# A windowed mix and a gated feed-forward layer: TensorE without a loop, down parts by token tile, and moved transposes, exponentials and last output

## The diff under test

TensorE's loop over groups 1 to 30, five turns of six groups, becomes straight code. A run no longer finishes one half before the next: it does all its halves for one pair of token tiles (`i` = 0), then for the other (`i` = 1), and it marks banks as left once per run. The banks of the token tiles are renumbered by `place`. In slot 8 the transposes stand between two runs, and the half (5, 1) moves there from slot 9; the two waits in front of the last pair of up matmuls move to the transposes. The last group takes its banks without the shift behind slot 8. Late exponentials go from slot 2 to slot 0 of the same group. The last output is copied, added and stored in two halves of two token tiles.

```diff
 RUNS_IN_SLOT = [
     (((-4, 1), (-3, 0)), ((-3, 1), (-2, 0))),
     (((-2, 1), (-1, 0)), ((-1, 1),)),
     (),
     (((0, 0),),),
...
-    (((k, 1), (k + 1, 0)),) for k in range(8)]
...
+    (((4, 1), (5, 0)), ((5, 1),)),
+    (((6, 0),),),
+    (((6, 1), (7, 0)),),
+    (((7, 1), (8, 0)),),
+]
-MAX_AT, SUB_AT, EXP_AT, SUM_AT, NORM_AT = (0, 9), (0, 10), (1, 2), (1, 7), (2, 3)
+MAX_AT, SUB_AT, EXP_AT, SUM_AT, NORM_AT = (0, 9), (0, 10), (1, 0), (1, 7), (2, 3)
-        def bank(par, j):
-            return (par + j + (j > XT_SLOT)) % 2
+        def bank(par, j, final=False):
+            return (par + j + (j > XT_SLOT and not final)) % 2
+        def place(t):
+            return 2 * (t % 2) + t // 2
...
-                if j == XT_SLOT + 1:
+                if j == XT_SLOT + 1 and not final:
                     pe.wait_ge(hid_done, q)
...
-                if j == XT_SLOT and not final:
-                    pe.wait_ge(conv_steps, (n + 2) * NC)
-                    pe.wait_ge(hid_done, q)
                 both(up_hi[:, 2, :], tail_lo[par], stop=True)
...
             def down(run):
                 for n, j, half, first in run:
                     down_waits(n, j, half, first)
-                    opens = (j, half) == (0, 0)
-                    for i in range(2):
+                for i in range(2):
+                    if any(half == 1 for _, _, half, _ in run):
+                        pe.wait_ge(bank_left, GT * (taken["runs"] - 1) + 2 * (i + 1))
+                        if i == 1 and taken["ended"]:
+                            pe.wait_ge(down_done, taken["ended"])
+                    for at, (n, j, half, first) in enumerate(run):
+                        opens = (j, half) == (0, 0)
                         for low in (False, True) if opens else (True, False):
-                            down_pass(n, j, half, i, low, enters=low != opens, leaves=low == opens)
+                            down_pass(n, j, half, i, low, enters=low != opens, leaves=low == opens,
+                                      leaves_bank=at == len(run) - 1)
+                taken["runs"] += 1
+                n, j, half, _ = run[-1]
+                taken["ended"] = half * (slot(n, j) + 1)
...
                     up(n, j, par, first, final)
-                    if j == XT_SLOT and not final:
-                        transposes(n + 1, 1 - par)
-                    for run in RUNS_IN_SLOT[j]:
+                    for at, run in enumerate(RUNS_IN_SLOT[j]):
+                        if (j, at) == (XT_SLOT, 1) and not final:
+                            pe.wait_ge(conv_steps, (n + 2) * NC)
+                            pe.wait_ge(hid_done, slot(n, j))
+                            transposes(n + 1, 1 - par)
...
-            with nc.Fori(0, (NG - 2) // PE_BODY, engines=[pe.engine], hint_back_edge=True) as it:
-                for i in range(1, PE_BODY + 1):
-                    group(PE_BODY * it + i, i % 2)
+            for n in range(1, NG - 1):
+                group(n, n % 2)
...
+            def copy_last():
+                act.wait_ge(out_copied, NG - 1)
+                for h in range(2):
+                    act.wait_ge(*((tiles_done, 1) if h == 0 else (down_done, slot(NG - 1, MT))))
+                    nc.scalar.copy(out_half[:].rearrange("p (h l d) -> p h l d", h=2, l=2)[:, h],
+                                   down_pairs[:, h, :, D:2 * D]).then_inc(half_copied, 1)
...
+            def add_last(par, stores):
+                dve.wait_ge(out_free[par], 16 * (stores + 1))
+                for h in range(2):
+                    dve.wait_ge(half_copied, NG + h)
+                    nc.vector.tensor_tensor(tiles_at(out_sb[par])[:, h], down_pairs[:, h, :, 0:D],
...
```

More of the change, by code:

```diff
@@ L67 @@
 XT_SLOT = 8
-RUNS_IN_SLOT = [(((-4, 1), (-3, 0)), ((-3, 1), (-2, 0))), (((-2, 1), (-1, 0)), ((-1, 1),)), (), (((0, 0),),)] + [
-    (((k, 1), (k + 1, 0)),) for k in range(8)]
+RUNS_IN_SLOT = [
+    (((-4, 1), (-3, 0)), ((-3, 1), (-2, 0))),
+    (((-2, 1), (-1, 0)), ((-1, 1),)),
+    (),
+    (((0, 0),),),
+    (((0, 1), (1, 0)),),
+    (((1, 1), (2, 0)),),
+    (((2, 1), (3, 0)),),
+    (((3, 1), (4, 0)),),
+    (((4, 1), (5, 0)), ((5, 1),)),
[3 more added lines that the diff above has]
+]
 LAST_RUNS = (((8, 1), (9, 0)), ((9, 1), (10, 0)), ((10, 1), (11, 0)), ((11, 1),))
@@ L106 @@
 DIFF_BANKS = (4, 5, 6, 7, 0, 1)
-PE_BODY = 6
 HALF = P // 2
@@ L171, in build @@
         down_ps = ps[:, 4 * 512:8 * 512].rearrange("p (b c) -> p b c", b=GT)
+        down_pairs = ps[:, 4 * 512:8 * 512].rearrange("p (h l c) -> p h l c", h=2, l=2)
         taps_loaded = [sem(f"taps_loaded{i}") for i in range(3)]
@@ L201, in build @@
         down_done = sem("down_done")
+        tiles_done = sem("tiles_done")
         bank_left = sem("bank_left")
@@ L267, in softmax_tiles, with tiles_at @@
             return w, st, spread
-        def bank(par, j):
-            return (par + j + (j > XT_SLOT)) % 2
+        def bank(par, j, final=False):
+            return (par + j + (j > XT_SLOT and not final)) % 2
+        def place(t):
+            return 2 * (t % 2) + t // 2
+        def tiles_at(tile):
+            return tile[:].rearrange("p (l h d) -> p h l d", l=2, h=2)
         def xt_bank(g, par):
@@ L358, in _ @@
             load_last(NG - 1, 1)
-            for g in range(NG - 4, NG):
+            for g in range(NG - 4, NG - 1):
                 store(g, g % 2, FIRST_GROUP if g + FIRST_GROUP < NG else FIRST_GROUP - NG)
+            last = out_own[:, (FIRST_GROUP - 1) * GX:FIRST_GROUP * GX].rearrange("p (l h d) -> p h l d", l=2, h=2)
+            for h in range(2):
+                sp.wait_ge(out_copied, NG + h)
+                sp.dma_start(last[:, h], tiles_at(out_sb[1])[:, h]).then_inc(out_free[1], 16)
             for i in range(2):
-                sp.wait_ge(out_free[i], 16 + 16 * NG // 2)
+                sp.wait_ge(out_free[i], 16 + 16 * NG // 2 + 16 * i)
         @block.gpsimd
@@ L409, in up @@
                         pe.wait_ge(weights_lo, c)
-                q, b = slot(n, j), bank(par, j)
-                if j == XT_SLOT + 1:
+                q, b = slot(n, j), bank(par, j, final)
+                if j == XT_SLOT + 1 and not final:
                     pe.wait_ge(hid_done, q)
@@ L465, in down_waits, with down_pass @@
                     pe.wait_ge(lo_done, slot(n, j) + 1)
-            def down_pass(n, j, half, i, low, enters, leaves):
+            taken = {"runs": 0, "ended": 0}
+            def down_pass(n, j, half, i, low, enters, leaves, leaves_bank):
                 p = (i + 2 * half + 2 * (j % 2)) % GT
                 part, width = (hid_lo[j % RING], D) if low else (hid_hi[j % RING], 2 * D)
-                if enters and half == 1:
-                    pe.wait_ge(bank_left, GT * slot(n, j) + 2 * (i + 1))
                 for rows, t in ((LOWER, p), (UPPER, (p + 2) % GT)):
-                    last = nc.tensor.matmul(down_ps[:, t, 0:width], part[rows, t * P:(t + 1) * P],
+                    last = nc.tensor.matmul(down_ps[:, place(t), 0:width], part[rows, t * P:(t + 1) * P],
                                             down_w[rows, j, 0:width], start=enters and (j, half) == (0, 0),
                                             stop=leaves and (j, half) == (MT - 1, 1))
[L480 to L483, removed]
+                    closes = leaves and half == 1
+                    if closes and i == 1 and rows == UPPER:
+                        last.then_inc(down_done, 1)
+                    elif closes and (n, j) == (NG - 1, MT - 1) and rows == UPPER:
+                        last.then_inc(tiles_done, 1)
+                    elif leaves and leaves_bank:
+                        last.then_inc(bank_left, 2 if closes and i == 1 else 1)
             def down(run):
@@ L609, in group @@
                         act.wait_ge(hid_done, q - 1)
-                    nc.scalar.activation(silu[j % 2][:], gate_ps[bank(par, j)], ACT.Silu).then_inc(silu_done, 1)
+                    nc.scalar.activation(silu[j % 2][:], gate_ps[bank(par, j, final)], ACT.Silu).then_inc(silu_done, 1)
                     if chunk is not None and (turn, j) == EXP_AT:
@@ L639, in _ @@
             hid_high(NG - 1, MT - 1, guarded=True)
-            copy_half(NG - 1)
+            copy_last()
         @block.vector
@@ L723, in add_out @@
                 dve.wait_ge(out_free[par], 16 * (stores + 1))
-                nc.vector.tensor_tensor(out_sb[par][:].rearrange("p (t d) -> p t d", t=GT),
-                                        down_ps[:, :, 0:D], out_half[:].rearrange("p (t d) -> p t d", t=GT),
+                nc.vector.tensor_tensor(tiles_at(out_sb[par]), down_pairs[:, :, :, 0:D],
+                                        out_half[:].rearrange("p (h l d) -> p h l d", h=2, l=2),
                                         ALU.add).then_inc(out_copied, 1)
+            def add_last(par, stores):
+                dve.wait_ge(out_free[par], 16 * (stores + 1))
+                for h in range(2):
```

(8 more changed lines are left out.)

## What the kernel has to compute

```python
def _attn_ref(x, weight_gen):                 # x (4, 4096, 192), weight_gen (4, 4096, 8, 7)
    w = np.exp(weight_gen - np.max(weight_gen, axis=-1, keepdims=True))
    w = w / (np.sum(w, axis=-1, keepdims=True) + 1e-09)
    x_pad = np.concatenate([np.zeros((B, 6, D)), x], axis=1)
    idx = np.arange(S)[:, None] + np.arange(7)[None, :]
    x_unf = x_pad[:, idx, :].reshape(B, S, 7, 8, 24)
    return np.einsum('bshk,bskhg->bshg', w, x_unf).reshape(B, S, D)

def _moe_ref(x, w_gate, w_val, w_out):        # x (16384, 192), up to 1536, back to 192
    g = x @ w_gate
    silu = g * (1.0 / (1.0 + np.exp(-g)))
    return silu * (x @ w_val) @ w_out
```

## Where the time went without the edit

| | before |
|---|---|
| median of 3 runs | 1297.28 us |
| profiled execution, own time | 1298.25 us |
| its span in the profile | 1296.5 us |
| TensorE matmuls busy | 1269.7 us, 98% |
| TensorE weight loads busy | 1108.8 us, 86% |
| VectorE busy | 976.4 us, 75% |
| ScalarE busy | 642.9 us, 50% |
| TensorE's share of the chain that ended last | 93% |

### One profiled run, no edit

The page is one execution under the profiler, slowest core; times in us unless marked ns, Lnnn a source line. Parts: engine busy times, 40 slices in busy tenths (PEclk is TensorE's granted clock), DMA queues, the critical chain, the costliest instruction groups (busy, mean ns, idle before and its releaser), DMA issues.

```text
span 1296.5 us, 33445 instructions
## 1 busy us (share of the span) xinstructions
PE 1269.7 (98%) x13467; PEld 1108.8 (86%) x13467; DVE 976.4 (75%) x1403; ACT 642.9 (50%) x1133; POOL 6.6 (1%) x14
## 2 busy tenths in 40 slices
PE   5999999999999999999999999999999999999998
PEld 3888888888888888888888888888888888888887
DVE  7977777777787777777788777887787777777743
ACT  6454555534644446545355454555454455544452
POOL 0000000000000000000000000000000000100000
PEclk9999999999999999999999999999999999999999
DMA  9111010111001110101110011101011100110000
GB/s 304 41 44 44 15 43 32 44 44 45 14 32 44 43 45 14 44 32 44 45 43 14 32 45 44 44 18 40 32 44 44 45 14 32 44 44 13 14 14 13
DMA packets 13562, 53.46 MB, mean 41 GB/s; under 512 B 1376, under 2 KB 4704, under 8 KB 13280
## 3 DMA queue, kind: packets, MB, share of 16 engines
q1 hardware_dynamic: 13408, 51.25, 11.5%
HBM read 38.66 MB, written 12.58 MB: 40 GB/s over the span
## 4 chain that ended last, share of the span: by engine, by line
PE 93%; DVE 1%; issue 1%; ACT 0%; DVEq 0%
PE ps L423 57%; PE ps L477 32%; PE ps L424 3%; DVE hid L765 1%; PE ps L394 1%; ACT silu L610 0%; DVE stat L739 0%; DVE out_sb L724 0%; ACT out_half L600 0%; DVE hid_lo L717 0%; DVE attn_main L697 0%; DVE stat L743 0%; DVE attn_tail L698 0%; DVE stat L741 0%; DVEq L764 0%
## 5 line engine op out<-in xcount | busy, mean ns | idle before, releaser
L610 ACT ACTIVATE silu<-ps 128x512 f32<-128x512 f32 x384 | 229.8, 599 | 608.3 <-PE ps L423 608.2
L765 DVE TENSOR_TENSOR hid<-ps,silu 128x512 f32<-128x512 f32 x384 | 264.7, 689 | 295.8 <-PE ps L424 216.0
L477 PE MATMUL ps<-down_w,hid_hi 64*128 64x384 f32 x3072 | 469.1, 356 | 0.0
L477 PE MATMUL ps<-down_w,hid_lo 64*128 64x192 f32 x3072 | 393.5, 252 | 0.0
L477 PEld LDWEIGHTS ps<-down_w,hid_lo 64*128 64x128 f32 x3072 | 293.4, 187 | 16.1
L477 PEld LDWEIGHTS ps<-down_w,hid_hi 64*128 64x128 f32 x3072 | 289.7, 184 | 12.2
L717 DVE TENSOR_TENSOR hid_lo<-hid,hid_hi 128x512 fp32r<-128x512 f32 x384 | 262.0, 682 | 0.1
L593 ACT CAST hid_hi<-hid 128x512 fp32r<-128x512 f32 x384 | 234.9, 612 | 2.0 <-DVE hid L765 1.9
L686 DVE TENSOR_TENSOR prod<-slab,probs 128x768 f32<-128x768 f32 x192 | 182.8, 953 | 3.9
L423 PE MATMUL ps<-xt_hi,up_hi 64*128 64x512 f32 x384 | 155.4, 405 | 9.7 <-DVE hid L765 8.6
L424 PE MATMUL ps<-xt_hi,up_hi 64*128 64x512 f32 x384 | 155.5, 405 | 0.0
(11 more groups left out here) (86 smaller groups left out, 2656.3 us busy)
## 6 DMA issues: line engine op xcount, KB each, us to landing
slab<-in_x SPq DMA_DIRECT2D x29, 960.0 KB
out<-out_sb SPq DMA_DIRECT2D x32, 384.0 KB, 2.3
probs<-in_weight_gen SPq DMA_DIRECT2D x1, 2912.0 KB, 17.2
slab<-in_x SPq DMA_DIRECT2D x2, 840.0 KB
up_raw<-in_moe_w_gate SPq DMA_DIRECT2D x4, 288.0 KB, 9.9
down_raw<-in_moe_w_out SPq DMA_DIRECT2D x2, 576.0 KB, 7.1
up_raw<-in_moe_w_val SPq DMA_DIRECT2D x4, 192.0 KB, 10.6
slab<-in_x SPq DMA_DIRECT2D x2, 288.0 KB, 4.8
```

The lines of the kernel that those rows point to most:

```text
L477: last = nc.tensor.matmul(down_ps[:, t, 0:width], part[rows, t * P:(t + 1) * P], down_w[rows, j, 0:width], start=enters and (j, half) == ( ...
L610: nc.scalar.activation(silu[j % 2][:], gate_ps[bank(par, j)], ACT.Silu).then_inc(silu_done, 1)
L765: nc.vector.tensor_tensor(hid[j % RING][:], value_ps[bank(par, j)], silu[j % 2][:], ALU.mult).then_inc(hid_done, 1)
```

## Measured

Change in run time: -1.6%.

The kernel takes 1277.60 us (median of 5 runs, 1276.62 to 1278.26) against 1297.57 us for the kernel before in the same comparison: 20.0 us less, a ratio of 0.9844 with a 95% interval of 0.9831 to 0.9858.

A forecast was written before the change was run, and what follows sets the result against it. TensorE, busy in 98% of the span, was taken to bound the kernel. Savings of 5.6, 3.9, 5, 3.5 and 0.8 us sum to 18.8 us, less 1 us for stalls: 1279.5 us, between 1274.5 and 1287 us.

The forecast's parts named there:

- Slot 9 behind the transposes: Slot 9's first pair, waiting for slot 8's product, takes 0.49 instead of 0.39 us; more work between saves 3.5 us.
- Run boundaries: A run following another at once waits about 0.08 us for its bank; turns by token tile save 5 us.
- The late exponential: Moved from slot 2 to slot 0, where ScalarE idles 3.24 us, it saves 7 times 0.8, 5.6 us.
- Back edges: Four back edges of TensorE's loop cost 3.9 us; the step with one alone is 1.1 us over plain.
- The end: The last output in two halves saves some 0.8 us behind the last matmul.
- A stall in slot 10: Transposes come 1.14 us later while slot 10 needs their split parts, with about 1 us to spare; costs 1 us.
- the strongest way to the other side: Slot 10 waits 0.7 us in each of 31 groups: 22 us come back, time 1300 us; chance of slower 0.04.

## Review

### Why the prediction was right

TensorE is busy for nearly all of the span, so the gain had to come from waits in its own stream, and the whole change takes several of them out, none of which makes up half of it. Tested alone, moving the transposes and half a down part in slot 8 gave 8.6 us (on top of straight code), the exponential in slot 0 gave 4.4 us, straight code 3.8 us, doing all halves of a run for one pair of token tiles before the other 2.4 us (on top of straight code), and the new end 1.8 us. That is 21.0 us together where the whole change gives 20.0 us. About 0.5 us is counted twice, because the moved half already fills part of a wait in the last group that the new end takes out; the rest is within the runs' intervals of 1.3 to 2.2 us either way. The main cause of the measured outcome is the first, and the largest single wait in it is that of slot 9 (the up matmuls of the tenth hidden tile) for VectorE's product of slot 8: without it every plain group (one without a late exponential and without a back edge) is 0.17 us shorter, 39.17 to 39.00 us on top of straight code, 5 us over the kernel. With that half moved alone and the transposes left in place, the plain group fell from 39.17 to 39.08 us, although the move adds a place where one run follows another at once, which costs 0.08 us.

The total was right; the terms were sized less well, and their errors offset each other. That the sum came within 1.9 us is in part luck:

- **Slot 9 behind the transposes: 3.5 us forecast, 8.6 us measured.** It was said that slot 9's first pair waits for VectorE's product and wouldn't with more work between. That mechanism was right and the term too small. The wait cost 0.17 us in a plain group, not 0.1 to 0.15, 5 us in all. Three more gains hung on the same move: the late sum and reciprocal on VectorE had made the product of slot 8 another 0.18 us late in seven groups (1.2 us); group 0, which had waited 1.1 us for the windowed sum inside slot 8, became 0.7 us shorter; and the last group became 0.5 us shorter. That is 7.4 us. Between the profiled executions another 0.8 us is a difference in the start of the kernel, where the change doesn't act.
- **Run boundaries: 5 us forecast, 2.4 us measured. This is the step that failed.** It was said that a run that follows another at once waits 0.08 us for its bank, and that taking the token tiles in turns puts enough work between at two such boundaries in each group. That holds in slot 0, where both runs have two halves. In slot 1 the second run is a single half, so its second pair of token tiles comes only one pass behind the pass that leaves those banks. There the wait of 0.07 us moved from the first pair of tiles to the second and is still there.
- **The late exponential: 5.6 us forecast, 4.4 us measured alone.** It was said that ScalarE has the room for it in slot 0, which holds. The extra 0.8 us in each of seven steps is all gone after the whole change, but ScalarE caused only 0.62 us of each; the other 0.18 us went with the move in slot 8.
- **Back edges: 3.9 us forecast, 3.8 us measured.** Straight code brought no delay of its own.
- **The end: 0.8 us forecast, 1.8 us measured.** The forecast was for the two halves of the last output; of that 0.3 us is shown, in the engines' work up to the last store, and the time in which a store lands varies too much to show more. What was overlooked is the last group's slot 9, which had kept the bank shift though no transposes follow there, and had waited 0.84 us for it.
- **A stall in slot 10, 1 us forecast: none measured.** With 1 us to spare and the transposes moved by 1.14 us, the forecast expected slot 10 to wait for the split parts of the transposed sum. They are ready 0.35 us before their use, because ScalarE, no longer busy with a product when the transposes end, starts on the split 0.63 us sooner behind them. So the strongest way to the other side didn't come.

### What to carry to other kernels

In a kernel whose bounding engine is busy for 98% of the span, list the starts of one recurring piece of work from the chain: long steps and the plain step then show waits that the busy share and the idle times hide. Here half of a down part, put between a product and its use, took away TensorE's wait for it, wherever the transposes stood. What matters is the shortest stretch between producer and consumer, so every run, the shortest too, has to be counted: a single half left the wait for its banks where a pair of halves lost it. Before a long step is put down to one instruction, look whether another engine does extra work in the same group.

### What the hardware showed that was not expected

A back edge of TensorE's loop did not cost the same each time: 1.14 us in one step before the change, 0.88 us in another, and with the late exponential in the same step 1.55 and 1.92 us where that alone costs 0.8. Nor did one edge cost the same in every kernel with this loop: the step of 1.14 us stood only 0.6 us over the plain one with the exponential moved alone, and 0.7 us with the end changed alone. The list of waits named VectorE's product as the releaser of a 0.86 us gap at one of them (at 300.26 us), but that product had ended at 299.67 us, and straight code alone took the gap away, so the name was a wrong inference.

The late exponential costs ScalarE two table loads of 1.28 us, and the second begins as soon as the exponential ends: 650.30 + 0.96 = 651.26 us, load at 651.28 us. It doesn't wait for what the Silu behind it waits for. The last pair of matmuls of slot 1, whose gate that Silu reads, begins 0.43 us after the load, and the same in groups 4 and 8:

```profile
651.71 0.39 PE L448 MATMUL ps<-tail_lo,up_hi 64*128 64x512 f32 x1
```

So the load can run in time in which ScalarE would have idled. The Trainium skill, page "ScalarE: Activation LUTs", section "What ACT_TABLE_LOAD costs", gives about 1283 ns for the load, which the 1.28 us here bear out, and about 1380 ns for a drain beside it, which no gap in this trace shows: the cast before the first load ends at 648.38 + 0.61 = 648.99 us, and the load starts at 649.01 us.
